# Delta-rule attention, gated MoE and soft MoE: VectorE's set-up of the triangular solve is reordered, and beta is loaded through another queue

**Profile.** One profiled execution on the slowest core, in us unless ns is written; L12 is line 12 of the kernel. 1 busy time (PEld: TensorE's weight loads), 2 busy tenths in 40 slices (PEclk: granted clock), 3 DMA queues, 4 the chain that ended last, 5 costly groups with the idle time before them and its releaser, 6 DMA issues.

```text
span 500.0 us, 21358 instructions
## 1 busy us (share of the span) xinstructions
PE 452.2 (90%) x9729; PEld 325.1 (65%) x9729; DVE 247.3 (49%) x499; ACT 227.7 (46%) x408; POOL 188.7 (38%) x329
## 2 busy tenths in 40 slices
PE   4665899999999999999999999999979999999982
PEld 3333467767767777777677776767767777754442
DVE  3899596357443665536373462843441332144123
ACT  1234465636545645455455553555534553424112
POOL 1001499811688215884038860188800000000000
PEclk9995999999999999999999999999999999999997
DMA  7999305400024400154000640000170085699949
GB/s 196 385 232 342 83 5 126 119 16 3 3 63 87 110 5 3 28 106 128 4 3 3 128 130 4 5 3 3 44 297 1 4 335 173 208 413 430 421 177 372
DMA packets 21002, 64.96 MB, mean 130 GB/s; under 512 B 2352, under 2 KB 3760, under 8 KB 20016
## 3 DMA queue, kind: packets, MB, share of 16 engines
q1 hardware_dynamic: 20208, 62.71, 38.7%
q10 hardware_dynamic: 704, 0.89, 0.7%
HBM read 58.87 MB, written 4.72 MB: 127 GB/s over the span
## 4 chain that ended last, share of the span: by engine, by line
PE 71%; POOL 6%; DMA 6%; DVE 5%; issue 4%; SPq 4%; ACT 1%; DVEq 0%; POOLq 0%
PE pA L1221 17%; PE pB L1221 17%; PE pKY L1123 4%; PE pD L1157 4%; PE pKY L1138 4%; DMA step_slab<-e_dram 3%; PE pKY L1172 3%; POOL prep_slab L486 3%; POOL prod_p L485 3%; DMA arena<-kq_dram 3%; PE pT L1237 3%; PE pG L1237 2%; PE pD L1245 2%; SPq L358 2%; PE pT L1107 2%
## 5 line engine op out<-in xcount | busy, mean ns | idle before, releaser
L485 POOL TENSOR_TENSOR prod_p<-prep_slab 128x30 f32<-128x30 f32 (+9 forms) x150 | 75.9, 506 | 47.5 <-DVE prep_slab L820 36.6
L753 DVE TENSOR_TENSOR arena<-a_sb,pB 128x512 f32<-128x512 f32 x41 | 28.2, 687 | 127.5 <-PE pB L1221 127.0
L486 POOL TENSOR_TENSOR prep_slab<-prep_slab,prod_p 128x30 f32<-128x30 f32 (+9 forms) x150 | 82.1, 548 | 11.7
L524 ACT ACTIVATE step_slab<-pKY 32x384 f32<-32x384 f32 x92 | 44.4, 483 | 33.8 <-PE pKY L1172 32.1
L1221 PE MATMUL pB<-whi,xhi 128*128 128x512 f32 x135 | 55.9, 414 | 0.0
L1221 PE MATMUL pB<-whi,xlo 128*128 128x512 f32 x135 | 53.5, 396 | 0.0
L1221 PE MATMUL pB<-wlo,xhi 128*128 128x512 f32 x135 | 52.7, 391 | 0.0
L1221 PE MATMUL pA<-whi,xhi 128*128 128x512 f32 x135 | 52.1, 441 | 0.0
L1221 PE MATMUL pA<-wlo,xhi 128*128 128x512 f32 x135 | 47.1, 401 | 0.0
L1221 PE MATMUL pA<-whi,xlo 128*128 128x512 f32 x135 | 46.6, 399 | 0.1
L466 POOL TENSOR_TENSOR arena<-arena,nrm 128x1152 f32<-128x1152 f32 (+1 forms) x11 | 21.1, 1914 | 47.0 <-DVE prep_slab L842 46.3
(11 more groups left out here) (284 smaller groups left out, 899.3 us busy)
## 6 DMA issues: line engine op xcount, KB each, us to landing
arena<-e_dram SPq DMA_DIRECT2D x7, 1536.0 KB, 14.5
arena<-kq_dram SPq DMA_DIRECT2D x44, 192.0 KB, 6.0
late_w<-e_dram SPq DMA_DIRECT2D x4, 1536.0 KB, 10.2
arena<-kv_dram SPq DMA_DIRECT2D x6, 768.0 KB, 5.4
arena<-kv_dram SPq DMA_DIRECT2D x24, 192.0 KB, 5.7
arena<-w3t_dram SPq DMA_DIRECT2D x2, 2048.0 KB, 20.0
arena<-w_dram SPq DMA_DIRECT2D x1, 4096.0 KB, 13.8
out_dram<-late_w SPq DMA_DIRECT2D x6, 576.0 KB, 5.5
```

Source lines behind the costliest of these rows:

```text
L485: link(nc.gpsimd.tensor_tensor(pv, a, x, ALU.mult))
L486: link(nc.gpsimd.tensor_tensor(dst, dst, pv, ALU.add))
L524: nc.scalar.activation(xs[quad(b), :], pKY[quad(quarter(g, b) ^ 1), bank(g, b), 0:DM], ACT.Copy).then_inc(y_done, 1)
L753: nc.vector.tensor_tensor(ab_tile(s, p)[:, half * HF:(half + 1) * HF], a_sb[:], up_bank(t, half, 1), ALU.mult).then_inc(ab_done, 1)
```

**Old kernel.**

| what | value |
|---|---|
| time, median of 3 (lowest to highest) | 499.52 us (497.52 to 501.76) |
| the profiled execution: its time, its span | 501.76 us, 500.0 us |
| mean granted TensorE clock | 0.976 |
| busy PE / DVE / ACT / POOL | 452.2 (90%) / 247.3 (49%) / 227.7 (46%) / 188.7 (38%) us |
| chain that ended last, by engine | PE 71%; POOL 6%; DMA 6%; DVE 5%; issue 4%; SPq 4% |
| DMA: q1 (SyncE) / q10 (ScalarE) | 62.71 MB, 38.7% / 0.89 MB, 0.7% |
| TensorE's fillers before the first solve (L1319) | 46.40 us to 50.58 us |
| TensorE before `solve_rows` of iteration 5 (L1138), idle | 0.5 us |

**Computes.**

```python
def _attn_ref(q, k, v, beta):                     # (4, 8, 768, 48); beta (4, 8, 768)
    k_n = k / (np.linalg.norm(k, axis=-1, keepdims=True) + 1e-06)
    state = np.zeros((B, H, D, D)); y = np.zeros_like(q)
    for t in range(S):
        kt, vt, bt = k_n[:, :, t], v[:, :, t], beta[:, :, t, None]
        y[:, :, t] = np.einsum('bhd,bhde->bhe', q[:, :, t], state)
        v_old = np.einsum('bhde,bhd->bhe', state, kt)
        state = state + bt[:, :, :, None] * np.einsum('bhd,bhe->bhde', kt, vt - v_old)
    return y

def _moe_ref(x, w1, w2, w3, w_out):               # x (3072, 384), F = 1024
    return ((x @ w1) * (x @ w2) @ w3) @ w_out

def _moe2_ref(x, phi, w1, w2):                    # soft MoE, 8 experts of 4 slots
    logits = x @ phi
    d = softmax(logits, axis=0); c = softmax(logits, axis=1)
    slots = expert_mlps(d.T @ x, w1, w2)          # relu, per expert
    return c @ slots

def reference(**kw):
    x = _attn_ref(q, k, v, beta).transpose(0, 2, 1, 3).reshape(3072, 384)
    return _moe2_ref(_moe_ref(x, ...), ...)
```

**Modification.** The eight loads of beta move from ScalarE's queue to SyncE's, behind both loads of w3t and ahead of the keys and queries of iteration 1. VectorE's wait for them moves from the middle of the set-up of iteration 0 to its head. The first of three Newton steps becomes a part of `set_up`. For iterations after the first two, the other two steps follow at once, ahead of the second `ab_mul` of step 0, and the rest of the set-up follows that `ab_mul`, in step 0 and no longer in step 1. `turn_back` moves from step 0 of the iteration that uses it to step 3 of the one before: ahead of the second `ab_mul`, or, with `scale`, behind it in iteration 1.

```diff
-ROOT_LINKS, ROOT_SPLIT = 14, 5
+ROOT_LINKS, ROOT_SPLIT = 14, 8
@@ sync
             load_w3t(0)
             load_w3t(1)
+            for b in range(B):
+                for s in (0, STEPS // 2):
+                    q = 32 * quarter(s, b) + H * s
+                    sp.dma_start(beta_sb[q:q + 2 * H], beta[...]).then_inc(beta_in, 16)
             reload_kq(1, 1)
@@ scalar
-            for b in range(B):
-                for s in (0, STEPS // 2):
-                    q = 32 * quarter(s, b) + H * s
-                    act.dma_start(beta_sb[q:q + 2 * H], beta[...]).then_inc(beta_in, 16)
@@ vector, set_up(n, p, k)
                 dve.wait_ge(gs_done, n * STEPS + STEPS)
-                if n > 1:
+                if is_first(n):
+                    dve.wait_ge(beta_in, 16 * 2 * B)
+                elif n > 1:
                     dve.wait_ge(pool_link, pool_base(n))
...
                 link(nc.vector.tensor_scalar(half_d, d, 0.5, None, ALU.mult))
+                newton(link)
                 assert link.k == ROOT_SPLIT
...
             def set_up_root(n):
-                for i in range(3):
-                    newton(n, i)
+                link = Link(dve, prep_link, prep_base(n) + ROOT_SPLIT)
+                newton(link)
+                newton(link)
...
-                if is_first(n):
-                    dve.wait_ge(beta_in, 16 * 2 * B)
@@ vector, body(n, p, k)
                     if t > 0:
                         x_low(t)
-                    if s == 0 and n > 1:
-                        turn_back(n, p)
-                    if s == 1 and fin and prep and n > 1:
-                        newton(n + 1, 2)
...
                     r_rows(g, p, s, n)
                     if n == 1 and s == 1:
                         set_up_root(2)
-                    if s == 1 and fin and prep:
-                        set_up_rest(n + 1, q, k)
+                        set_up_rest(2, 0, 1)
...
                     if s == 0 and prep:
                         set_up(n + 1, q, k)
-                    if s == 3 and fin and prep:
+                        if n > 1:
+                            set_up_root(n + 1)
+                    if s == 3 and fin and prep and n > 1:
                         scale(n + 1)
+                        turn_back(n + 1, q)
                     ab_mul(t, ts, 1, tp)
-                    if s == 0 and prep and n > 1:
-                        newton(n + 1, 0)
-                        newton(n + 1, 1)
+                    if s == 3 and n == 1:
+                        scale(n + 1)
+                        turn_back(n + 1, q)
                     if g == 2:
                         first_pt(1, 0, STEPS)
+                    if s == 0 and prep and n > 1:
+                        set_up_rest(n + 1, q, k)
```

More of the change, by code:

```diff
@@ L365, in _ @@
             load_w3t(1)
+            for b in range(B):
+                for s in (0, STEPS // 2):
+                    q = 32 * quarter(s, b) + H * s
+                    sp.dma_start(beta_sb[q:q + 2 * H], beta[32 * b + H * s:32 * b + H * s + 2 * H]).then_inc(beta_in, 16)
             reload_kq(1, 1)
@@ L578, in _ @@
                 act.dma_start(*kq_piece(0, 0, i, 1)).then_inc(kq_first[i], 16)
-            for b in range(B):
-                for s in (0, STEPS // 2):
-                    q = 32 * quarter(s, b) + H * s
-                    act.dma_start(beta_sb[q:q + 2 * H], beta[32 * b + H * s:32 * b + H * s + 2 * H]).then_inc(beta_in, 16)
             def pt_copy(n, i):
@@ L793, in set_up, with newton @@
                 link(nc.vector.tensor_scalar(half_d, d, 0.5, None, ALU.mult))
+                newton(link)
                 assert link.k == ROOT_SPLIT
-            def newton(n, i):
-                link = Link(dve, prep_link, prep_base(n) + ROOT_SPLIT + 3 * i)
+            def newton(link):
                 half_d, root, q = sys_s[:, 2], sys_s[:, 1], sys_s[:, 3]
```

**Estimate beforehand.** VectorE's chain for iteration 0 was taken to bound the start and TensorE, almost never idle, the loop: 499.5 + 10.5 (start) + 10.4 (loop stalls) - 1.5 (turn back) - 1.5 (hidden waits) = 517.4 us; predicted 517 us, 508 to 524.

**Outcome.** Run time went up by 4.6%.

| | before | after |
|---|---|---|
| time, median of 4 (lowest to highest) | 498.75 us (497.52 to 501.76) | 521.64 us (520.17 to 524.58) |
| ratio of times (95% interval) | | 1.046 (1.039 to 1.053) |
| the profiled execution: time, span | 501.76, 500.0 us | 521.95, 520.2 us |
| mean granted TensorE clock | 0.976 | 0.954 |

A forecast was written before the change was run, and what follows sets the result against it.

The forecast's parts named there:

- The start: Before the loop: VectorE's chain for iteration 0 waits for beta, starts some 13 us late; loop about 10.5 us late.
- Beta was put at 28 us: SyncE's queue, served in order behind both w3t loads: beta lands near 28 us.
- 2.5 us of slack: TensorE before the loop: fillers end at 50.58 us, VectorE's chain at 48.02 us, so 2.5 us of the delay is absorbed.
- The stalls in the loop: Iterations 2, 3 and 4, step 0: Newton steps delay the second product by 2.5 us; TensorE stalls about 2 us.
- the wait for the low part of x: Iterations 2 to 4: rest of the set-up (2.6 us) stands ahead of it, costing TensorE about 1.2 us more.
- The 0.8 us forecast for iteration 1: Loop, iteration 1: a loss of 0.8 us, beside 3.2 us in each of three later iterations; +10.4 us together.
- the turn back: Moved to step 3, out of the way of the next first solve by 2.1 us; TensorE waited only 0.5 us: -1.5 us overall.
- hidden instruction waits: Loop: some of TensorE's instruction waits may hide in the new stalls, -1.5 us.

**Why the prediction was right.**

The forecast was slower, 517 us with a range of 508 to 524; measured were 521.64 us.

**The main cause is that beta's eight loads stood in SyncE's queue behind 4 MB of w3t, and the first solve waited for them from its first instruction.** They landed at 31 us, VectorE stood idle for 16.33 us, and the first step of the loop came 15.5 us late out of 20.2 us in the spans. With the loads back in ScalarE's queue and all else changed, the kernel was 1.4% slower than the one before (span 504.9 us) instead of 4.6%; with them in SyncE's queue but ahead of phi, wot and w3t the span was 505.6 us (one run); with this part alone put into the kernel before it was 514.4 us, 2.7% slower. The Trainium skill, on the page "DMA: Bandwidth & Descriptors", section "Queues, rings and completion order", says that on each DMA engine "descriptors are consumed in ring order". The trace agrees: moved ahead of w3t in the same queue, the same loads were there by 14.1 us. But the order within the queue is the smaller part of the delay. Most of it came before, when SyncE issued: the last of the eight left it at 20.6 us and had left ScalarE at 8.8 us.

**The start was forecast at +10.5 us and measured at +15.5 us.** This was the term of the sum that was mis-sized, in two places. Beta was put at 28 us and landed at 31 us, 1.9 us behind the second w3t load. Its loads were themselves slow to issue: 9.56 us for eight loads that took 5.31 us in ScalarE's queue before and 4.83 us at the front of SyncE's. And TensorE was given 2.5 us of slack because its fillers, placeholder products ahead of the first solve, ended that much behind VectorE's chain. But the fillers wait for the same chain: the first of them needs VectorE's first right-hand side. Before, that was ready at 44.59 us, 1.8 us before the fillers began, and they ran from 46.40 to 50.58 us at a clock of 0.65. After, VectorE let the first one go at 61.08 us, and they took 5.28 us at 0.52; the solve began 2.07 us behind the chain's end where it had been 2.5. Of a chain 16.3 us late, 0.8 us and not 2.5 us were swallowed.

**The stalls in the loop were forecast rightly in place, and the wait for the low part of x in size.** The argument was that three Newton steps ahead of a product that TensorE waits for cost about 2 us, and the rest of the set-up ahead of the low part of x 1.2 us more: 3.2 us in each of three iterations. The first stall measured 1.98, 1.97 and 1.95 us. Of the second, TensorE stood still only 0.35 us in one iteration and not at all in the others, since behind the first stall it ran at half clock: four transposes and nine products took 4.62, 4.42 and 4.14 us instead of 2.66 us. In two runs with the same loop and only the start altered (beta first in SyncE's queue, and the wait for beta moved back), where the clock stayed at 1.00 behind the same stall of iteration 4, it waited 1.04 us and the stretch took 3.99 us, 1.33 us longer than before. So the wait forecast at 1.2 us is worth 1.3 us, and the half clock, which the forecast did not have, another 0.2 to 0.6 us. The Trainium skill's page "TensorE: Matmul & The Clock Gate", section "What's actually happening", has the idle array at 1.2 GHz; here the granted clock was 0.51 in the 3.3 us that began 1.3 us after the first of these stalls, and 1.00 during it. The trace shows the page's level, but behind the pause and not in it. With the extra Newton steps and the rest of the set-up put back behind those products all three losses were gone.

**That the net loss, 3.07, 2.84 and 3.06 us a time, is so near 3.2 us is in part luck.** The stalls with their slow clock come to 3.9, 3.7 and 3.4 us, and against them an instruction wait of TensorE fell away in each of these steps, 0.89, 0.85 and 0.88 us before. The 0.8 us forecast for iteration 1 did not come: up to its first step 0.27 us were lost, and up to its second 0.85 us came back, where such a wait went from 1.18 to 0.32 us.

**One loss was overlooked: 1.72 us at the first step of iteration 2.** In iteration 1 scale and turn back stand behind the product and so ahead of the low part of x, for which TensorE waited 1.7 us. With scale and turn back in their old places this loss was gone.

**The gains were forecast at 1.5 us for the turn back and 1.5 us for hidden instruction waits; some 5 us came back in the last iterations alone.** There, 2.56 us are an instruction wait of TensorE within one state step, 1.28 us the half clock behind it, and 0.5 us the wait for VectorE ahead of the solve of iteration 5, from which the forecast drew its 1.5 us for the turn back. That wait was gone also with the turn back in its old place, so the reason given for this gain failed. Over all the state steps TensorE's instruction waits fell from 6.7 us to 0.9 us. Why they fell is not shown: the largest went only where the turn back had moved, and the stalls alone did not hide it. So the loop cost 4.8 us net where 7.4 us were forecast, and the two errors, 5 us too little at the start and 2.6 us too much in the loop, partly cancelled.

**What to carry to other kernels.**

A small load that the first chain of work waits for belongs ahead of the large ones in its queue, or into another queue; and a wait belongs beside the instruction that needs the data: moving only the wait back from the head of the chain to its use took the delay of the loop from 15.5 to 9.1 us. Filling another engine's idle time with work for a later stage pays only behind the instruction that the busy engine waits for: 2.5 us of Newton steps ahead of it cost 2 us of stall, and what followed mostly ran at half clock. Two such moves can hang together: with the set-up back behind those products, GpSimd started and ended later, and the turn back, left ahead of another of them, cost TensorE a stall of 1.7 us in each of three iterations. Before slack is read off a gap, look whether what fills the gap hangs on the same chain.

**What the runs showed of the hardware that was not expected.**

- Issuing eight 12 KB loads took SyncE 9.56 us behind 4 MB still in its queue, and 4.83 us with little in it. Two loads made the difference: the first behind w3t took 4.66 us and the second 2.07 us, the other six 0.42 us each. In the kernel before, where keys of 192 KB came behind w3t instead, the first two of them took 4.92 and 2.08 us. The later loads of that queue did not suffer: the keys of iteration 1 were issued from 21.09 to 26.13 us instead of from 11.70 to 22.80 us, and TensorE could use them at 36.17 us (36.41 us before). They had waited in the queue anyway.
- TensorE's clock fell to half behind some short pauses and not behind others. Of fifteen stalls of 1.67 to 1.98 us at the same place in the loop, in the five kernels that have the reordered set-up, it fell behind thirteen, in some from the end of the stall on and in others up to some 1.3 us later, and stayed at 1.00 behind two, of 1.94 and 1.96 us. Of two instruction waits at the same place it fell behind one of 2.56 us and not behind one of 2.28 us.
- A small VectorE copy (L842, in the kernel after L843; 128x32) took 2.00 us wherever GpSimd's product of 128x1152 ran beside it and 0.20 us where it didn't, and that product took 3.16 us and not 2.12. So it was four times in the kernel before and three times with the set-up put back behind the products of step 0; in the kernel after it never was. In the same way an instruction of VectorE on 128x32 (L792) took 1.22 us beside a GpSimd instruction of 1.27 us (L478) and 0.18 us alone.
- An instruction wait of 2.3 to 2.6 us within the state step of step 20 stood in three kernels and was missing or below 0.8 us in five others with the same instructions on TensorE in the same order. Those of 0.84 to 0.89 us in the second steps of iterations 2 to 4 stood only in the two kernels whose loop was the one before. What decides it stays open.
